# Attention written out for all eight head pairs, with the hash marks of the first heads moved between engines

**Profiler page.** How to read it: one execution, slowest core, us unless ns; L and a number is a source line. 1 busy time by engine, 2 the same in 40 slices (tenths; PEclk the granted TensorE clock), 3 DMA queues, 4 the chain that set the end, 5 groups by cost and what they waited for, 6 DMA issues and landing times.

```text
span 621.5 us, 10327 instructions
## 1 busy us (share of the span) xinstructions
PE 613.6 (99%) x3361; PEld 537.0 (86%) x3361; DVE 453.4 (73%) x849; ACT 393.5 (63%) x730; POOL 206.3 (33%) x189
## 2 busy tenths in 40 slices
PE   9899999999999999999999999999999999999997
PEld 6799999999999987888888888888888888888886
DVE  7999989999899868975575555676666576746562
ACT  7689898989898857654454444565555355445452
POOL 8459789797886620000000000000000132323330
PEclk9999999999999999999999999999999999999999
DMA  7676878767786422320000000011210023231321
GB/s 190 165 180 159 207 203 200 187 159 192 203 196 155 95 67 69 119 69 18 0 1 0 1 1 2 18 51 51 52 53 17 1 68 103 61 93 51 84 69 52
DMA packets 48549, 56.83 MB, mean 91 GB/s; under 512 B 29897, under 2 KB 33153, under 8 KB 48513
## 3 DMA queue, kind: packets, MB, share of 16 engines
q1 hardware_dynamic: 48224, 56.32, 35.2%
q10 hardware_dynamic: 288, 0.06, 0.0%
HBM read 25.29 MB, written 3.19 MB: 46 GB/s over the span
## 4 chain that ended last, share of the span: by engine, by line
PE 97%; DVE 1%; issue 0%; ACT 0%; POOL 0%; ACTq 0%; POOLq 0%
PE pv_out L1046 11%; PE out L1465 11%; PE h L393 11%; PE scores L988 10%; PE probs_t L1020 10%; PE acc L1272 7%; PE acc L1273 7%; PE acc L1274 7%; PE h L374 7%; PE h L375 7%; PE h L376 7%; PE probs_t L956 1%; PE probs_t L1056 1%; PE probs_t L957 1%; DVE pt_lo L865 1%
## 5 line engine op out<-in xcount | busy, mean ns | idle before, releaser
L865 DVE TENSOR_TENSOR pt_lo<-probs_t,pt_hi 128x512 fp32r<-128x512 f32 x144 | 94.1, 681 | 18.8 <-ACT pt_hi L737 18.5
L1317 POOL TENSOR_TENSOR st<-st 128x1 f32<-128x1 f32 x12 | 10.0, 831 | 284.7 <-DVE st L1412 284.7
L1149 ACT ACTIVATE u_sb<-h 128x512 f32<-128x512 f32 x48 | 28.7, 598 | 112.4 <-PE h L376 112.4
L737 ACT ACTIVATE pt_hi<-probs_t 128x512 fp32r<-128x512 f32 x144 | 80.0, 593 | 22.2 <-PE probs_t L1020 22.2
L717 ACT ACTIVATE probs<-held,nmax 128x768 f32<-128x768 f32 x96 | 90.0, 938 | 3.4 <-DVE held L859 2.8
L859 DVE TENSOR_SCALAR_CACHE_REDUCE held<-scores 128x768 f32<-128x768 f32 x96 | 90.6, 945 | 1.4 <-PE scores L988 1.4
L1046 PE MATMUL pv_out<-pt_hi,v_hl 128*128 128x256 f32 x288 | 75.3, 296 | 0.0
L1020 PE MATMUL probs_t<-id_sb,probs 128*128 128x128 f32 x576 | 71.3, 273 | 2.3 <-DVE bits L822 2.2
L1046 PE MATMUL pv_out<-pt_lo,v_hl 128*128 128x256 f32 x288 | 71.4, 282 | 0.0
L1020 PEld LDWEIGHTS probs_t<-id_sb,probs 128*128 128x128 f32 x576 | 65.6, 141 | 5.1 <-DVE bits L822 2.5
L1227 DVE TENSOR_SCALAR u_sb<-u_sb 128x512 f32<-128x512 f32 x48 | 20.5, 426 | 66.5 <-ACT u_sb L1149 66.4
(11 more groups left out here) (143 smaller groups left out, 1501.5 us busy)
## 6 DMA issues: line engine op xcount, KB each, us to landing
w_raw<-in_w SPq DMA_DIRECT2D x16, 512.0 KB, 4.3
qk_raw<-in_qk_t SPq DMA_DIRECT2D x15, 384.0 KB, 5.0
q_hh<-qk_hi SPq DMA_DIRECT2D x30, 192.0 KB, 4.5
w_raw<-in_w SPq DMA_DIRECT2D x16, 256.0 KB, 2.6
v_raw<-in_v SPq DMA_DIRECT2D x16, 192.0 KB, 3.2
moved<-pv_sb SPq DMA_DIRECT2D x16, 192.0 KB, 3.9
inv_all<-inv_rows SPq DMA_DIRECT2D x16, 192.0 KB, 4.4
out<-osb SPq DMA_DIRECT2D x12, 256.0 KB, 2.0
```

Of the source, the lines that this page charges most:

```text
L737: nc.scalar.activation(blocks(pt_hi, jj, g), bankful(g), ACT.Copy).then_inc(s_ph[g], 1)
L865: nc.vector.tensor_tensor(blocks(pt_lo, jj, g), bankful(g), blocks(pt_hi, jj, g), ALU.subtract).then_inc(s_pl[g], 1)
```

**Old kernel.**

| | before |
|---|---|
| median of 3 runs | 623.85 us (623.53 to 625.03) |
| profiled execution, own time | 623.93 us |
| its span | 621.5 us |
| TensorE busy, matmuls | 613.6 us (99%) |
| TensorE weight loads, beside them | 537.0 us (86%) |
| VectorE busy | 453.4 us (73%) |
| ScalarE busy | 393.5 us (63%) |
| GpSimd busy | 206.3 us (33%) |
| instruction DMA, both queues | 0.45 MB in 37 packets |

**Task.**

```python
q_bits = (np.einsum('bhsd,dk->bhsk', q, proj) > 0).astype(np.int64)
k_bits = (np.einsum('bhsd,dk->bhsk', k, proj) > 0).astype(np.int64)
mask = q_bucket[:, :, :, None] == k_bucket[:, :, None, :]   # buckets: the bits as a number
scores = np.where(mask, scale * np.matmul(q, k.transpose(0, 1, 3, 2)), -1000000000.0)
attn = np.exp(scores - np.max(scores, axis=-1, keepdims=True))
attn = attn / (np.sum(attn, axis=-1, keepdims=True) + 1e-09)
out = np.matmul(attn, v)
...
h = x @ w_in
g = h * np.tanh(np.where(h > 20.0, h, np.log1p(np.exp(np.minimum(h, 20.0)))))
x = g @ w_out
...
h = x @ w_in2
solu = h * softmax(h)
out = (layer_norm(solu) * g_ln) @ w_out2
```

**Change tried.**

`attention_loop` becomes a plain Python loop, so that all eight pairs are written out with constants on TensorE, VectorE and ScalarE. The marks of the first two heads change engines: for head 0 the low query copy goes from VectorE to GpSimd, the key marks from GpSimd to VectorE and the second half of the query marks from VectorE to ScalarE; for head 1 all marks go from VectorE to ScalarE, into its instruction order after the exponentials of head 0. `minus_lo` moves from `bits` to `marks`, so that `lower_sums(2)` waits for the DMA of the marks of head 1 instead of the query marks of head 1. On TensorE the waits of `bit_sums` for the split q and k go ahead of the transposes, and the order of the matmuls in `first_bit_sums` changes.

```diff
--- before.py
+++ after.py
@@ -120,7 +120,7 @@
         s_lo = sem("qk_lo_ready")
         s_first = sem("pool_first_parts")
         s_first_a = sem("act_first_parts")
-        s_mk1 = sem("dve_second_query_marks")
+        s_mk1 = sem("act_second_query_marks")
         s_dh = [sem("qk_hi_placed_0"), sem("qk_hi_placed_1")]
         s_dh0 = [sem("first_q_hi_placed_0"), sem("first_q_hi_placed_1")]
         s_dl = [sem("qk_lo_placed_0"), sem("qk_lo_placed_1")]
@@ -171,7 +171,7 @@
             p_low = sb(att, "p_low", [P, DH + P], F32R)
             p_up = sb(att, "p_up", [P, DH + 2 * P], F32R)
             p_up_halves = p_up[:, DH:].rearrange("p (a n) -> p a n", a=2)
-            minus_lo = bits[DH:DH + BITROWS]
+            minus_lo = marks[DH:DH + BITROWS].bitcast(F32)
             q_hh = sb(att, "q_hh", [P, 2, SEQ], F32R)
             q_lm = sb(att, "q_lm", [P, 2, SEQ], F32R)
             k_hl = sb(att, "k_hl", [P, 2, SEQ], F32R)
@@ -335,10 +335,8 @@
         with nc.Block() as block:
             def attention_loop(eng, body):
 
-                body(0)
-                with eng.Fori(1, NPAIR - 1) as t:
+                for t in range(NPAIR):
                     body(t)
-                body(NPAIR - 1)
 
             def early(tile, f):
                 if isinstance(f, int):
@@ -593,7 +591,6 @@
                     pool.wait_ge(ldq[s], LOAD * (head + s))
                     if isinstance(i, int) and i == 2:
                         pool.wait_ge(s_first_a, 6)
-                        pool.wait_ge(s_mk0, 1)
                         for half in range(2):
                             pool.wait_ge(s_dh0[half], LOAD)
                     if i >= 2:
@@ -669,12 +666,10 @@
                 pool.wait_ge(s_hi0, 1)
                 pool.wait_ge(s_hi, 1)
                 nc.gpsimd.tensor_copy(k_hm[0:DH, 0], qk_hi[DH:P, 0]).then_inc(s_first, 1)
-                pool.wait_ge(s_first, 1)
-                pool.wait_ge(s_bit, 1)
-                pool.wait_ge(c_first, 16)
-                from_, f, addend = mark_rows(32, 0)
-                nc.gpsimd.tensor_scalar(marks_at(k_hm, 0, 0), from_, f, addend, ALU.mult, ALU.add).then_inc(s_first, 1)
+                pool.wait_ge(s_lo0, 1)
+                nc.gpsimd.tensor_copy(q_lm[0:DH, 0, 0:HALF], qk_lo[0:DH, 0, 0:HALF]).then_inc(s_first, 1)
                 pool.wait_ge(s_first, 2)
+                pool.wait_ge(s_first_a, 3)
                 split_qk(1, 1, 0)
                 split_v(0, 0, 0)
 
@@ -727,8 +722,7 @@
                     upto(s_bit, act, i)
                     if isinstance(i, int) and i == 2:
 
-                        act.wait_ge(s_mk1, 2)
-                        act.wait_ge(s_mk, 1)
+                        act.wait_ge(s_md, MARKED - UNMARKED)
                     nc.scalar.activation(minus_lo, bit_bank()[DH:DH + BITROWS], ACT.Copy,
                                          scale=-1.0).then_inc(s_neg, 1)
 
@@ -745,6 +739,20 @@
                         upto(s_add, act, i - 1)
                     nc.scalar.activation(pv_sb[:, h, 2 * P * k:2 * P * (k + 1)], po[:, :],
                                          ACT.Copy).then_inc(s_pe, 1)
+
+                def query_marks(i, half, done):
+
+                    act.wait_ge(s_bit, i + 1)
+                    from_, f, addend = mark_rows(0, half)
+                    nc.scalar.activation(marks_at(q_lm, i, half), from_, ACT.Identity, bias=addend,
+                                         scale=f).then_inc(done, 1)
+
+                def second_marks():
+
+                    act.wait_ge(s_bit, 2)
+                    rows = slice(0, FIRST_ROWS)
+                    nc.scalar.activation(marks[rows], bits[rows], ACT.Identity, bias=factor[3][rows],
+                                         scale=factor[2][rows]).then_inc(s_mk, 1)
 
                 act.wait_ge(c_sign, 4)
                 halves_of = [slice(0, HALF), slice(HALF, SEQ)]
@@ -768,6 +776,8 @@
                                      scale=f).then_inc(s_first_a, 1)
                 nc.scalar.activation(q_hh[0:DH, 0, HALF:SEQ], qk_hi[0:DH, 0, HALF:SEQ], ACT.Copy).then_inc(s_first_a, 1)
                 nc.scalar.activation(q_lm[0:DH, 0, HALF:SEQ], qk_lo[0:DH, 0, HALF:SEQ], ACT.Copy).then_inc(s_first_a, 1)
+                act.wait_ge(c_rows, 1)
+                query_marks(0, 1, s_first_a)
                 exp(0, 0)
                 exp(0, 1)
 
@@ -785,6 +795,11 @@
                             if p == 1:
                                 lower_sums(i + 2)
                             exp(t, jj + 3)
+                            if first and p == 0:
+                                second_marks()
+                                query_marks(1, 0, s_mk1)
+                            if first and p == 1:
+                                query_marks(1, 1, s_mk1)
                             pv_out(pair_of(t, jj) - 1, i if p else i - 1, h if p else 1 - h, (p - 1) % GROUPS)
                 attention_loop(act, body)
 
@@ -818,7 +833,7 @@
 
                     upto(s_mk, dve, i - 1)
                     if isinstance(i, int) and i == 2:
-                        dve.wait_ge(s_mk1, 2)
+                        dve.wait_ge(s_mk1, 1)
                     nc.vector.tensor_tensor(bits[0:BITROWS], bit_bank()[0:BITROWS], minus_lo,
                                             ALU.is_gt).then_inc(s_bit, 1)
 
@@ -826,29 +841,18 @@
 
                     dve.wait_ge(s_bits, i + 1)
                     if i == 1:
-                        dve.wait_ge(s_mk0, 3)
-                        dve.wait_ge(s_first, 2)
-                        dve.wait_ge(s_first_a, 4)
+                        dve.wait_ge(s_mk0, 2)
+                        dve.wait_ge(s_first_a, 7)
                     nc.vector.tensor_scalar(bits[0:FIRST_ROWS], first_bits[0:FIRST_ROWS], 0.0, None,
                                             ALU.is_gt).then_inc(s_bit, 1)
 
-                def query_marks(i, half):
-
-                    dve.wait_ge(s_bit, i + 1)
-                    from_, f, addend = mark_rows(0, half)
-                    nc.vector.tensor_scalar(marks_at(q_lm, i, half), from_, f, addend, ALU.mult,
-                                            ALU.add).then_inc(s_mk1 if i else s_mk0, 1)
-
                 def mark(i):
                     if not exists(i, NHEAD):
                         return
                     dve.wait_ge(s_bit, i + 1)
-                    second = isinstance(i, int) and i == 1
-                    if not second:
-                        upto(s_md, dve, MARKED * (i - 1) - UNMARKED)
-                    rows = slice(0, FIRST_ROWS if second else BITROWS)
-                    nc.vector.tensor_scalar(marks[rows], bits[rows], factor[2][rows], factor[3][rows], ALU.mult,
-                                            ALU.add).then_inc(s_mk, 1)
+                    upto(s_md, dve, MARKED * (i - 1) - UNMARKED)
+                    nc.vector.tensor_scalar(marks[0:BITROWS], bits[0:BITROWS], factor[2][0:BITROWS],
+                                            factor[3][0:BITROWS], ALU.mult, ALU.add).then_inc(s_mk, 1)
 
                 def row_max(n, j):
 
@@ -875,15 +879,17 @@
                     dve.wait_ge(s_den, i + 1)
                     nc.vector.reciprocal(inv[:, h], inv[:, h]).then_inc(s_inv, 1)
 
-
-                dve.wait_ge(s_lo0, 1)
-                nc.vector.tensor_copy(q_lm[0:DH, 0, 0:HALF], qk_lo[0:DH, 0, 0:HALF]).then_inc(s_mk0, 1)
                 dve.wait_ge(c_rows, 1)
                 dve.wait_ge(c_first, 16)
                 dve.wait_ge(c_both, 3)
                 first_bit(0)
-                for half in range(2):
-                    query_marks(0, half)
+
+                dve.wait_ge(s_bit, 1)
+                dve.wait_ge(c_rows_k, 1)
+                for tile, row in ((k_hm, 32), (q_lm, 0)):
+                    from_, f, addend = mark_rows(row, 0)
+                    nc.vector.tensor_scalar(marks_at(tile, 0, 0), from_, f, addend, ALU.mult,
+                                            ALU.add).then_inc(s_mk0, 1)
                 row_max(0, 0)
                 row_max(1, 1)
                 row_max(2, 0)
@@ -900,18 +906,13 @@
                             probs_lo(t, jj, 0)
                             if start:
                                 first_bit(1)
-                                mark(1)
                             else:
                                 row_max(n + 3, jj + 3)
-                            if first and p == 1:
-                                query_marks(1, 0)
                             if p == 2:
                                 row_sums(i, h)
                             probs_lo(t, jj, 1)
                             probs_lo(t, jj, 2)
                             if p == 1:
-                                if first:
-                                    query_marks(1, 1)
                                 bit(i + 2)
                             row_max(n + 4, jj + 4)
                             if p == 2:
@@ -930,14 +931,13 @@
```

(19 more changed lines are left out.)

**Estimate beforehand.** TensorE was taken to bound the kernel. Terms: 2.4 us for both early waits, plus 0.3 for cheaper waits and seams, minus 0.2 for marks, sum 2.5 us: 621.4 us, range 619.5 to 624.2, faster with 0.66.

**Effect.** The edit cost 0.59% of the run time.

| | before | after |
|---|---|---|
| median of 7 runs | 624.10 us (623.53 to 625.17) | 628.37 us (626.85 to 629.75) |
| after / before | | 1.0059, 95% interval 1.0045 to 1.0073 |
| profiled execution, own time | 623.93 us | 628.75 us |
| its span | 621.5 us | 626.6 us |
| instruction DMA | 37 packets, 0.45 MB | 50 packets, 0.63 MB |

The changed kernel is slower by 4.3 us. TensorE's work is the same (3361 matmuls before and after). What ends last is not: the page's chain went almost through TensorE alone before (PE 97%), and now has GpSimd, the DMAs and the DMA queue in it.

A forecast was written before the change was run, and what follows sets the result against it.

The forecast's parts named there:

- That TensorE's work bounds the kernel, and that the time to win is in the first 24 us: TensorE busy for all of 36.00 us behind the start; before 24 us it waits twice, 2.2 and 0.6 us.
- The chain of the long wait: Head 1's query marks on VectorE delay lower sums, bits and TensorE's transposes (23.82); the change starts transposes 2.3 us earlier.
- both waits: TensorE's waits before 24 us: 2.2 us for head 2's bits, 0.6 us for head 1's query marks; 2.4 us won.
- Cheaper waits on TensorE: Cheaper waits and loop seams on TensorE were together estimated to win 0.3 us.
- Writing the loop out has nearly nothing to win: Behind the start TensorE has no idle time at a loop seam, so writing out wins nearly nothing.
- The rival that was named: Fetching straight code starves TensorE 0.6 us in each of six new bodies, 3.6 us: 625.0 us; no separate chance given.
- The loss of 0.2 us for two marks in a row in head 0: In head 0 VectorE makes two marks in a row, counted as 0.2 us against the gain.

**Why the prediction was wrong.**

The main cause of the slowdown is two parts of the change, which cost 3.3 and 4.3 us where the third wins 3.3. The marks of the first two heads on other engines, with `minus_lo` and the order of `first_bit_sums` ("start changes"), alone: 620.7 us, 3.3 us under the 624.0 of the kernel before. With attention written out as well: 624.0 us, 3.3 us back. With TensorE's wait for `qk_lo` moved ahead of the transposes as well, which is the whole change: 628.4 us, 4.3 us more. Alone on the kernel before, writing out cost 4.0 us (628.05; 3.6 by the executions at the full clock alone) and the moved wait 4.6 us (628.61).

**That TensorE's work bounds the kernel, and that the time to win is in the first 24 us: right.** The start changes alone took 0.56% off the time (ratio 0.9944, 0.9922 to 0.9967).

**The chain of the long wait: right, and near to its numbers.** The prediction had the lower sums of head 2 run at 20.3, the bits end at 21.4 and the transposes start at 21.5. They ran at 20.20, ended at 21.55 and started at 21.60. It counted 2.4 us for both waits; from the bit sums of head 0 to those of head 1 the changed kernel is 2.96 us shorter. The term was small by about 0.5 us.

**"Cheaper waits on TensorE", 0.3 us of gain: this step failed, and it is the largest miss.** The diff moves the wait for the split q and k from the bit sums to the front of the transposes, and the prediction has no term for that: it counts waits as something that becomes cheaper and does not ask when `qk_lo` is ready. In a typical head of the kernel before it was written 0.8 us after the transposes had begun (85.93 against 85.11 us) and 1.2 us before the bit sums read it (87.13). The wait was free behind the transposes and is not free ahead of them. In the twelve heads from 2 to 13, `qk_lo` ended after the start of the transposes in ten, by 0.02 to 0.93 us, 4.0 us in sum. That sum alone is near the 4.3 us measured, though it leaves out that a delay in one head shifts the next. In the kernel after TensorE is idle for 4.8 us in six such waits by the table of waits; by the stretches of eight score matmuls in front of the transposes, which take 1.40 us undisturbed and longer in eight heads, it is 6.7 us. The wait also closes a ring, and the chain that ended last runs through it (start, us, what):

```profile
123.30 0.52 DVE marks L854
...
123.83 0.79 SPq L480
...
128.09 4.13 DMA moved<-pv_sb
...
132.46 0.49 POOL x_f L622
...
138.70 1.85 POOL qk_lo L605
...
140.60 1.53 PE probs_t L1015 x12
```

VectorE's marks release the DMA queue, which places them and only behind them issues the DMA of `moved` (3.8 to 5.5 us). GpSimd then sums and scales x (1.84 and 2.24 us undivided) and does the three steps of the split that end in `qk_lo`, and only then do TensorE's transposes start. Behind these come ScalarE's high parts and VectorE's minima and next marks. So in the heads where this chain ends last, time won on TensorE alone does not shorten it. The chain went from 97% TensorE to 74%, with 7% GpSimd, 6% DMA and 3% DMA queue. No run has the start changes and the moved wait with the loop kept, so how much of the 3.3 us of the start would survive the ring there is not known.

**"Writing the loop out has nearly nothing to win": right as it stands, but it was taken as "nothing to lose" too, and that step failed.** TensorE was never idle at a loop seam, but writing out cost 4.0 us alone, 3.3 us on top of the start changes. The rival that was named, instructions that come too late, put 3.6 us on it, near the 3.3 us measured, but by a mechanism that does not show: TensorE has no idle time of 0.6 us a pair of heads for want of instructions, and instruction DMAs grew only from 37 to 50 packets. The likeness of the sizes is luck. What the traces show in its place has three parts, for the kernel with start changes and written-out code against the one with start changes and the loop, by the times of the bit sums:

- 1.19 us at the start, up to the bit sums of head 0. VectorE's `qk_lo` takes 1.96 us in place of 1.34, since GpSimd's copy to `k_hm` now gets in ahead of its second half (1.95 to 1.97 us in all four kernels that are written out on all three engines, 1.33 or 1.34 in the four others), and VectorE's first mark is held up likewise (0.98 us in place of 0.47). With only TensorE written out this part is missing.
- About 0.12 us a head, 1.45 us in twelve heads: 0.06 from three waits on one matmul of TensorE, shown by splitting them up (step from 0.94 to 0.84 us, an undisturbed head from 13.33 to 13.27; the time by 0.3%, which is likely and not certain), and 0.05 from ScalarE's `pt_hi`, which starts 0.69 us behind the transposes and not 0.64. In both the written-out code has the wait that comes last on a separate wait instruction (0.05 us on TensorE, 0.02 on ScalarE) ahead of the work, and in the loop the work carries it itself. For ScalarE this is read from the records and was not taken away by a run.
- About 0.74 us more in two heads (0.49 us in each in place of 0.12), where the marks of VectorE fall into GpSimd's scaling of x and take 1.31 and 1.30 us (at most 0.94 in the kernel with the loop).

The three add up to 3.4 us, beside 3.3 measured. That the shifted pace of the heads makes the marks fall there fits all traces, but it was not set by an experiment: the order in which the two engines meet changed in each variant. This part is also that of one profiled execution.

**The loss of 0.2 us for two marks in a row in head 0: too small.** Up to the bit sums of head 0 the changed kernel lost 0.74 us. With the loop kept the start changes lost nothing there (0.30 us earlier); the loss came with the written-out code.

The sum as measured, each part on top of the one before: 3.3 us off for the start, 3.3 on for writing out, 4.3 on for the wait, so 4.3 us slower and not 2.5 us faster.

**How VectorE and GpSimd meet.** A mark takes 0.47 us undisturbed. Where it meets work of GpSimd it can end later, 0.21 us behind GpSimd's instruction: of the 112 marks of heads 2 to 15 in the eight traces 77 took 0.55 us or more, and each of these ended 0.20 to 0.23 us behind one. With that end 1.54, 1.61, 1.10 and 1.09 us behind the mark's start, in the two written-out kernels above, it takes 1.75, 1.83, 1.31 and 1.30 us. The Trainium skill, SBUF — State Buffer, section "Who interferes with whom", says of the pair of ports that the two engines share: "Whoever issues first gets the shared pair for the whole instruction". The traces agree in both orders. At the start of the kernel before VectorE is first, its two `qk_lo` take 1.33 us and GpSimd's copy 1.04; in the kernel after GpSimd is first, its copy takes 0.88 us and VectorE's pair 1.95. Before:

```profile
4.23 1.33 DVE L809 SCALAR_TENSOR_TENSOR qk_lo<-qk_raw,signs_sb,qk_hi 128x384 fp32r<-128x384 f32 x2
...
5.21 1.04 POOL L671 CAST k_hm<-qk_hi 64x768 fp32r<-64x768 f32 x1
```

After:

```profile
4.20 1.95 DVE L824 SCALAR_TENSOR_TENSOR qk_lo<-qk_raw,signs_sb,qk_hi 128x384 fp32r<-128x384 f32 x2 [0.21 <-ACT qk_hi L761]
...
4.86 0.88 POOL L668 CAST k_hm<-qk_hi 64x768 fp32r<-64x768 f32 x1 [0.22 <-ACT qk_hi L761]
```

**What to carry to other kernels.**

For each wait that a change moves, look up when its signal comes, not what a wait costs: the timeline has the end of the releasing instruction and the start of the waiting engine's next one. Where the signal comes first, the wait is free (here by 1.2 us at the old place); where it comes later, the difference is the price (0.8 us at the new place in that head, 4.0 us over twelve heads). An early wait on an engine that is busy all the time can also tie it to a ring through slower engines. And try a bundle part by part: here the start changes alone are worth 3.3 us (620.7 us), and two parts that look neutral in the diff cost 3.3 and 4.3.

**What the runs showed of the hardware that was not expected.**

- **A loop with registers ran faster than the same code written out.** 624.0 us against 628.05, with equal matmuls and equal waits; the register instructions on TensorE cost nothing that shows (it was busy for all of 36.00 us from 24 to 60 us), and waits on them and on the instructions beside them were done with a microsecond ahead of the matmul.
- **Waits stacked on one matmul cost time although only the last is still pending.** From the end of VectorE's `pt_lo` to the weight load it takes 0.05 us with one wait and 0.11 to 0.12 with three: the last to come then stands on a separate wait instruction of 0.05 us.
- **A held VectorE instruction shows as a long one, not as idle time.** The marks' 1.75 us stand as busy time in the timeline, and the table of waits does not name GpSimd as what held them.
- **Idle time of TensorE at the start and a lower clock behind it.** In the profiled execution of the kernel with attention written out and nothing else changed TensorE was idle for 2.2 us up to 24.3, and then had the lower of its two levels, 1.2 GHz (granted clock 0.50 of full), for about 3 us. There it made 6 matmuls in a microsecond, where the kernel before made 10 in the same one (busy time of PE, PEld, DVE, ACT, POOL, then granted clock, DMA share, GB/s):

```profile
20.00:24.00 4.00, 1.63 (x8) 1.34 (x8) 3.25 (x5) 0.81 (x2) 2.66 (x2) 1.00 0.92 240
...
26.00:27.00 1.00, 1.00 (x6) 1.00 (x6) 1.00 (x2) 1.00 (x4) 0.00 (x0) 0.50 0.95 286
```

  The matmuls of that stretch lost 1.6 us against the kernel before. The kernel before has the same 2.2 us of idle time: in 6 of 16 of its executions on one chip the mean granted clock was 0.996 or 0.997, and they took 625.2 to 626.3 us, the other ten 623.2 to 624.2. With the start changes, which take that idle time away, none of 4 executions with the loop and none of 10 with attention written out and the wait in its old place had a mean clock under 0.999. That the idle time brings the lower clock about was not tested by itself.
